# Local attention scores of the later batches: queries and keys laid out by the halves of a block instead of by the heads of a pair

### What does this kernel compute?

```python
q_d = q.reshape(B, H, Sd, factor, D).mean(axis=3)      # and k_d, v_d
out_up = np.repeat(sm_attn(q_d, k_d, v_d), factor, axis=2)
mask = np.abs(pos[:, None] - pos[None, :]) < factor    # factor = 4
scores = np.where(mask, scale * np.matmul(q, k.transpose(0, 1, 3, 2)), -1e9)
out_local = np.matmul(softmax(scores), v)
x = (out_up + out_local) as 2304 x 512
h = x @ w_in;   x = (h - np.tanh(h)) @ w_out           # first dense stage
h = x @ w2_in;  x = (h * np.cos(h)) @ w2_out           # second dense stage
```

### What was edited?

Queries and keys of batches 1 to 3 are laid out on the host with the half of the block selecting the 64 rows, and the 64-wide columns ordered by pair and head. The tile has the same size and comes in one transfer as before. The score matmul of pair, half `hf` and head `p` now reads rows `hf*64` on and writes rows `p*64` on of bank 6 + `hf`. Number, shapes and place in the program of all instructions stay as they are on every engine; only operands differ. In PSUM the scores now lie by half and then by pair, where they lay by pair and then by half. The normalisation writes them back in the old order, so transposes and mixes are untouched. Batch 0 keeps its layout, since GpSimd forms sums from it.

```diff
                         for p in range(2):
                             rows = slice(p * D, (p + 1) * D)
-                            mm = MM(ps[rows, bank + slot // 4, slot % 4 * KW:(slot % 4 + 1) * KW], qb[i][rows, cols], kb[i][rows, cols],
-                                    start=by_dve, stop=(by_dve or slot % 4 == 3))
+                            if b == 0:
+                                mm = MM(ps[rows, bank + slot // 4, slot % 4 * KW:(slot % 4 + 1) * KW], qb[i][rows, cols], kb[i][rows, cols],
+                                        start=False, stop=(slot % 4 == 3))
+                            else:
+
+                                pair, hf = slot // 2, slot % 2
+                                window, cols = slice(hf * D, (hf + 1) * D), slice((2 * pair + p) * KW, (2 * pair + p + 1) * KW)
+                                mm = MM(ps[rows, bank + hf, pair * KW:(pair + 1) * KW], qb[i][window, cols], kb[i][window, cols],
+                                        start=True, stop=True)
...
             def normalise(u):
+                kind, b = UNITS[u][:2]
...
-                p = pr_of(u)[0:n, 0:k * w].rearrange("p (b h k) -> p b h k", b=2, k=w)
+                if kind == "local" and b > 0:
+
+                    p = pr_of(u)[0:n, 0:k * w].rearrange("p (h b k) -> p b h k", b=2, k=w)
+                else:
+                    p = pr_of(u)[0:n, 0:k * w].rearrange("p (b h k) -> p b h k", b=2, k=w)
...
         for hf, (q0, qn, k0) in enumerate(HALVES[n]):
-            qkx[:, n, :, :, 0, :, hf, :] = qp[:, :, :, :, k0:k0 + KW]
-            qkx[:, n, :, :, 1, :, hf, :] = kp[:, :, :, :, k0:k0 + KW]
+            for i, a in enumerate((qp, kp)):
+                qkx[0, n, :, :, i, :, hf, :] = a[0, :, :, :, k0:k0 + KW]
+                qkx[1:, n, hf, :, i, :, :, :] = a[1:, :, :, :, k0:k0 + KW].transpose(0, 2, 3, 1, 4)
```

### What does the profiler show before the change?

How to read it: one execution, slowest core, us unless ns; L and a number is a source line. 1 busy time by engine, 2 the same in 40 slices (tenths; PEclk the granted TensorE clock), 3 DMA queues, 4 the chain that set the end, 5 groups by cost and what they waited for, 6 DMA issues and landing times.

```text
span 911.4 us, 15813 instructions
## 1 busy us (share of the span) xinstructions
PE 901.1 (99%) x6231; PEld 834.0 (92%) x6231; DVE 532.6 (58%) x1086; ACT 376.6 (41%) x1055; POOL 145.6 (16%) x167
## 2 busy tenths in 40 slices
PE   8999999999999999999999999999999999999998
PEld 7789999999999999999999999999989999998997
DVE  5744454454445445433343887777777777777775
ACT  6744443443344333432222443443434443443433
POOL 6488300200001000000089810000000000000000
PEclk9999999999999999999999999999999999999999
DMA  9963013811015600201234401001001000000000
GB/s 307 373 144 74 1 59 96 178 59 47 1 36 141 155 1 7 99 1 35 81 94 139 160 1 35 36 1 36 36 0 35 36 1 1 35 1 1 36 0 36
DMA packets 24638, 59.57 MB, mean 65 GB/s; under 512 B 2292, under 2 KB 5492, under 8 KB 24564
## 3 DMA queue, kind: packets, MB, share of 16 engines
q1 hardware_dynamic: 22212, 50.01, 16.4%
q0 software_dynamic: 2352, 8.55, 5.3%
HBM read 49.12 MB, written 9.44 MB: 64 GB/s over the span
## 4 chain that ended last, share of the span: by engine, by line
PE 90%; DMA 4%; SPq 4%; POOL 1%; issue 0%; ACT 0%; POOLq 0%
PE ps L491 42%; PE ps L536 22%; PE ps L517 21%; DMA qkd<-qkf_in 4%; SPq L283 2%; PE ps L409 1%; PE ps L460 1%; PE ps L418 1%; PE ps L449 1%; PE ps L433 1%; PE ps L427 1%; POOL wi_lo L998 1%; SPq L271 1%; SPq L286 0%; SPq L264 0%
## 5 line engine op out<-in xcount | busy, mean ns | idle before, releaser
L491 PE MATMUL ps<-xh,wi_hi 128*128 128x384 f32 x768 | 262.3, 342 | 1.7 <-POOL wi_lo L998 1.5
L491 PE MATMUL ps<-xh,wi_lo 128*128 128x384 f32 x768 | 258.0, 336 | 0.0
L491 PE MATMUL ps<-xl,wi_hi 128*128 128x384 f32 x768 | 257.4, 335 | 0.0
L491 PEld LDWEIGHTS ps<-xh,wi_hi 128*128 128x128 f32 x768 | 144.2, 188 | 9.8 <-POOL wi_lo L998 2.4
L491 PEld LDWEIGHTS ps<-xl,wi_hi 128*128 128x128 f32 x768 | 144.3, 188 | 4.0
L491 PEld LDWEIGHTS ps<-xh,wi_lo 128*128 128x128 f32 x768 | 144.1, 188 | 0.0
L639 ACT ACTIVATE gh<-rem 128x384 fp32r<-128x384 f32 x96 | 50.7, 528 | 213.1 <-PE ps L536 141.8
L831 DVE TENSOR_TENSOR ps<-ps,fn 128x384 f32<-128x384 f32 x96 | 54.2, 564 | 137.1 <-ACT fn L627 136.9
L517 PE MATMUL ps<-gh,wo_hi 128*128 128x384 f32 x384 | 132.4, 345 | 0.0
L517 PE MATMUL ps<-gl,wo_hi 128*128 128x384 f32 x384 | 128.5, 335 | 0.0
L517 PE MATMUL ps<-gh,wo_lo 128*128 128x384 f32 x384 | 128.4, 334 | 0.0
(11 more groups left out here) (87 smaller groups left out, 1110.2 us busy)
## 6 DMA issues: line engine op xcount, KB each, us to landing
qk<-qkx_in SPq DMA_DIRECT2D x20, 512.0 KB, 4.5
wi_raw<-w_in_in SPq DMA_DIRECT2D x32, 256.0 KB, 6.9
wo_raw<-w_out_in SPq DMA_DIRECT2D x8, 1024.0 KB, 9.0
qkd<-qkf_in POOLq DMA_DIRECT2D x9, 576.0 KB, 6.2
vb<-vx_in SPq DMA_DIRECT2D x20, 256.0 KB, 3.7
y_between<-stage SPq DMA_DIRECT2D x6, 768.0 KB, 4.0
x<-y_between SPq DMA_DIRECT2D x6, 768.0 KB, 4.7
out<-stage SPq DMA_DIRECT2D x18, 256.0 KB, 2.2
```

Of the source, the lines that this page charges most:

```text
L491: mm = MM(ps[:, h_bank(s), 0:NT], w, xx[:, kc, :], start=(n == 0), stop=(n == last))
```

### How long did it take before?

| | |
|---|---|
| median of three runs | 915.22 us (913.98 to 916.27) |
| the profiled execution, its own time | 913.28 us |
| its span | 911.4 us |
| TensorE matmul busy | 901.1 us, 99% |
| VectorE, ScalarE, GpSimd busy | 58%, 41%, 16% |
| scores of local units, L409 | 640 records, 23.8 us busy |
| mixes of local units, L449 | 640 records, 16.5 us busy, in four shapes |
| granted TensorE clock | full throughout |

### Faster or slower?

New time over old: 0.9947, so faster.

| | before | changed |
|---|---|---|
| median | 914.24 us (913.42 to 916.27, 7 runs) | 909.96 us (908.97 to 912.21, 7 runs) |
| ratio, 95% interval, as recorded (the two medians alone give 0.9953) | | 0.9947 (0.9933 to 0.9961) |
| profiled execution, its own time | 913.28 us | 909.46 us |
| its span | 911.4 us | 907.6 us |
| granted TensorE clock, mean | 1.000 | 0.995 |

The gain is 4.3 us, where the forecast was 4.8 us and a time of 910.4 us.

The account below looks back on a forecast made before the run. TensorE's own steps bound the kernel from 129 to 282 us; eleven units on the chain of waits at 0.44 us save 4.8 us, all else nothing: 915.22 - 4.8 = 910.4 us, range 907.9 to 913.2.

Parts of the forecast that it names:

- The price of the new block: Scores of 15 units: each block falls from 1.63 to 1.19 us, saving 0.44 us, with ends 0.40 and 0.46.
- The nearer row: Unit 17's mixes, 54 columns in half their matmuls, 1.16 us: 6 columns more than the mixes' 58 cost 0.02 to 0.03.
- The upper end: Score block: if the mixes' whole 0.61 us body grew with the columns, 0.06 us more, so 1.23 us.
- What I argued from the mixes alone: Score matmuls: four quarters overlap as in the mixes, 1.17 us; the no-overlap rival keeps 1.63 us and 915.2, chance 0.07.
- The rule on weight loads: Score blocks: 8 loads a unit in the open would cost 0.43 us, leaving no gain; supports the no-overlap rival, chance 0.07.
- Units 9 and 10 save nothing: Scores before 57.76 us: their saving is hidden by TensorE's wait for GpSimd's weight splits, so it counts as nothing.
- One aside: Units 9 and 10: if GpSimd's weight splits were done 0.9 us sooner, the two would count as well.
- Units 28 and 29 save nothing: Ahead of unit 30: their 0.88 us becomes waiting for batch 3's four transfers; rival that all 13 units count, 909.5, chance 0.08.
- The side condition: Batch 3's four transfers: loads and stores overlap other additions than before, put at 0 with 1 us either way.
- The sign that unit 11's scores follow the last wait at the same distance: After GpSimd's last split: distance to unit 11's scores about as before, the wait up to 0.9 us longer in all.
- Normalisation and loads: Normalisation costs nothing, 0 to 0.1 us a unit either way, within 1.2 us of slack; nothing waits for loads in the steady stretch.

Follow-up runs that it names:

- the last two runs: Changed kernel with each score matmul streaming 32, then 128 key columns in place of 64: 909.53 and 912.92 us, one run each.
- zeros: Changed kernel with four matmuls of zeros ahead of each of four waits for GpSimd's weight split in hidden step 4: 909.53 us, ratio 0.9941.
- half innermost: Changed kernel with the two innermost score loops exchanged, so the half changes with every matmul and the head with every second: 910.24 us, one run.
- two banks: Kernel before, its two diagonal quarters each writing a bank of its own: 915.18 us, one run.
- side by side: Changed kernel with both halves read from the tile's first 64 rows, so only the two upper quarters work: 914.93 us, one run.
- early transfers: First of batch 3's four transfers issued one unit sooner: in the changed kernel 908.78 us, ratio 0.9931; in the kernel before 914.69 us, ratio 0.9995.

### Why was the prediction right?

**The price of the new block** (1.19 us forecast, 0.44 saved): 1.178 us, and 1.631 before, by the start times in ns, so 0.453 saved. The nearer row, the mixes at 54 and 58 columns, was the right one to go by, and the last two runs say why: from 32 to 64 columns the block is all but flat. The upper end, a body proportional to the columns, holds nowhere that was measured: from 64 to 128 columns the body grows from 0.477 to 0.835 us, which is less than double.

**The time.** That 909.96 us lies 0.4 us from the forecast 910.4 is in part luck. The median before is 914.24 us in the result, 1.0 us under the 915.22 that the forecast starts from, and the gain was 0.5 us short of 4.8. In the profiled execution two things that the forecast has otherwise go against each other: units 28 and 29 saved, and the clock fell.

**Four quarters against two.** What I argued from the mixes alone is shown: two quarters take 1.63 us in both of the positions tried, and on the diagonal with one bank or two, and four take 1.18 us. All forms with four quarters used two banks.

**The rule on weight loads.** The page of the Trainium skill quoted in the prediction ("TensorE: Matmul & The Clock Gate", Part 3, The mechanism) has loads overlap with matmuls in flight only when they go to another group of rows; the same section also lets a load for the background weight buffer be pulled ahead, which the prediction left out. By the rule as the prediction has it, exchanging the loops should have changed the block. It didn't, 1.178 us both ways, and the two quarters in the same rows were no slower than the diagonal ones. The measurement decides: at 64 x 64 in plain float32 the rule isn't seen. Whether the exception is what the runs show can't be told from them.

**Units 9 and 10 save nothing.** Right: alone they give 0.9997 (0.9984 to 1.0010). One aside was wrong. With the splits 0.9 us sooner the two would still not have counted, because TensorE waited 1.47 us for them in all; the prediction had left out the wait of 0.63 us ahead of 56.34.

**Units 28 and 29 save nothing, since the wait for the transfers grows from 0.29 to 1.2 us.** Right for the most part on average, wrong for the profiled execution. I take the wait as the step into unit 30's scores less 0.27 us. In six profiles with short scores there and the transfers in their old place (changed kernel twice, old layout for 9 and 10, zeros, half innermost, 32 columns) it is 0, 1.77, 0.87, 1.87, 0.47 and 0.27 us, 0.9 on average. In five with the old scores' length or nearly (before, 9 and 10 alone, two banks, side by side, 128 columns) it is 0.36, 0.08, 0, 0 and 0.64 us, 0.2 on average. So of the 0.9 us that the two units save, some 0.7 went into waiting, and with so few profiles the rest is not told from nothing. In the profile with no wait among the six the last addition took 8.9 us, and with 32 columns 8.6, where the other four took 9.4 to 11.05. The side condition, 1 us either way for transfers that overlap otherwise, was needed.

**What the forecast left out: the clock.** The forecast treated the wait for GpSimd's split as cover that costs nothing. In the changed kernel's profile TensorE's clock fell to half behind it, and 2.4 us were lost. Units 28 and 29, which saved after all in that execution, made good a part of that: 3.8 us of span against 4.8 forecast. The sign that unit 11's scores follow the last wait at the same distance failed accordingly: 68.48 - 57.84 = 10.6 us, where it was 66.07 - 57.76 = 8.3 us. Over the runs the mean clock was 0.9978 in 18 executions of before beside the experiments, 0.9965 in 14 of the changed kernel. Times the span that is 2.0 and 3.2 us, so up to 1.2 us of the gain was lost to the clock; some of it lies where TensorE waits anyway, and a run's mean doesn't say where the clock fell.

Are the shorter scores of units 9 and 10 its cause? The shares of executions under full clock lean that way: 14 of 14 of the changed kernel and 5 of 6 with the early transfers, 9 of 12 with only these two new, but 24 of 35 of the kernel before, 9 of 12 of it with early transfers, and 2 of 6 with all but these two. The profiles lean the other way. Without the zeros, the clock fell around the split in the seven profiles with a lead of 17.0 to 17.9 us at unit 9, and stayed full there in the five with 15.0 to 16.7 us. Two of the seven (two banks, and the kernel before with early transfers) have the old scores' length in units 9 and 10, and one of the five, the early transfers, has the new scores. In that one the clock had fallen between 30 and 40 us instead (mean there 0.66), and TensorE waited 1.42 us for the split. So the lead that TensorE has before either unit's scores tells all twelve profiles apart, and the layout of the two units does not. The two blocks were 0.1 to 0.75 us shorter in all than the old ones in the profiles with the new scores, and whether that brings the fall in further executions is not shown. What makes the lead differ from one execution to the next stays open too.

**Normalisation and loads.** The 15 normalisations take 10.4 us, 691 ns each, as before (10.4, 692); transposes wait 0.3 us in all, as before. From unit 35's scores to the end the span is 536.4 us against 536.8, the difference being that unit's own block. Ahead of the split, in two profiles with new scores (changed kernel again, half innermost), TensorE waited 0.41 and 0.46 us for the tile of unit 10 to be loaded. The prediction had no such wait; it falls into the time that the split hides.

### What carries over to other kernels?

If small matmuls use two quarters of the array, look for another group in the same kernel that uses four: its price, taken between the large matmuls around it, forecast the change here to 0.01 us. Then count only the places where TensorE sets the pace. Work that gets shorter just behind the start of a chain of transfers on which a later step waits is turned into waiting, until the transfers are started sooner as well; and time hidden in a wait for another engine isn't free of cost, since the clock fell behind such waits here. Before the edit is blamed for that, compare how far TensorE was ahead of the other engine when the edited work started.

### What did the runs show of the hardware?

- In plain float32, 16 matmuls of 64 x 64 weights and 64 columns took a body (from the start of the first record to that of the last) of 0.93 us on two quarters and 0.477 us on four. With four quarters 32, 64 and 128 columns took 0.449, 0.477 and 0.835 us.
- Two quarters on the diagonal writing one bank, the same two writing a bank each, and two side by side made no difference (1.63 us in all three forms). Two quarters one above the other weren't tried.
- TensorE's clock fell to 1.2 GHz between 54 and 66 us in 7 of the 14 profiles, five of them with the new scores in units 9 and 10. In these TensorE waited 2.1 to 3.2 us in all for the weight split (in two of them 0.28 us of it at or behind the fall); in the 7 that kept 2.4 GHz it waited 0.5 to 2.2 us. The two ranges touch.
- Three additions by transfer of 576 KB each, on the same queue, took 6.2, 6.9 and 9.9 us in a row; the last is long in every profile with the transfers in their old place, 8.6 us or more, and 11.05 at most. With the transfers one unit sooner it took 6.75 to 8.2 us.
